# Attention stage of a fused attention and mixing kernel: another order of the instructions on every engine, and a few pieces moved between engines

## The edit

It touches the attention stage alone: the begin, and the slots that prepare a next half batch.

- Begin, loads: the six loads of the first chunks' gates are issued in another order and signal separately for a_re and a_im, and the gates of half batch (0, 1) are loaded ahead of q and k of half batch (0, 0).
- Begin, pieces: the order on PE, ACT, DVE and POOL is new. Of the first products of q and k some change places between DVE and POOL, the rounding of two angles goes from DVE to ACT, and the copies of outputs (copy_x) of chunks 0 and 1 from ACT to DVE.
- Slots: the order is new. In each, the rounding of the three angles (round_angle) goes from DVE to ACT, two copies of transposed k (copy_k) from DVE to ACT, and two copies of outputs (copy_x) from ACT to DVE. On ACT the rounding is an activation Identity with 12582912.0 as bias.
- PE gets a few waits in the begin, and the load of q and k waits for the state steps that read k as well as for the outputs.

```diff
             t, done, decay = ((qq, q_first, ta), (kk, k_first, tb))[of_k]
@@ -394,6 +399,8 @@
                 pe.wait_ge(tk_done[j], b * NC + c + 1)
                 if c > 0 or later(b):
                     pe.wait_ge(a_done, b * 2 * NC + 2 * (c - 1) + j + 1)
+                elif j == 1:
+                    pe.wait_ge(e_done, 2 * CP)
                 for n in range(HB):
                     cols = slice((j * HB + n) * P, (j * HB + n + 1) * P)
...
                     last = nc.tensor.matmul(bA[j][:, n * P:(n + 1) * P], kt[0:D2, cols], qt[0:D2, c % 2, cols],
@@ -403,6 +410,8 @@
             def state_step(b, c):
                 if c % CP == 0:
                     pe.wait_ge(v_in[c // CP], b * 16 + 16)
+                if not later(b) and c < CP:
+                    pe.wait_ge(k_first[c], 3)
                 if c > 0 or later(b):
                     pe.wait_ge(sn_done, b * (NC - 1) + c)
...
                 for h in range(H):
@@ -419,6 +428,8 @@
                     pe.wait_ge(s_done, b * (NC - 1) + c)
                 if (c > 0 or later(b)) and j == 0:
                     pe.wait_ge(x_done, b * NC + c)
+                elif j == 0:
+                    pe.wait_ge(e_done, 2 * (CP - 1))
                 pe.wait_ge(a_done, b * 2 * NC + 2 * c + 1 + j)
                 for n in range(j * HB // 2, (j + 1) * HB // 2):
...
                     outs = [bY[i * ROWS:i * ROWS + m, n * P:(n + 1) * P] for i, m in enumerate((ROWS, D))]
@@ -485,51 +496,51 @@
 
             def first():
                 pe.wait_ge(const, 6)
+                cumulate_logs(0, 0, 0)
                 cumulate_angles(0, 0, 0)
                 cumulate_angles(0, 0, 1)
-                cumulate_logs(0, 0, 0)
                 cumulate_logs(0, 0, 1)
                 cumulate_angles(0, 0, 2)
                 cumulate_logs(0, 0, 2)
                 transposes(0, 0, 0)
+                transposes(0, 0, 1)
                 cumulate_angles(0, 1, 0)
-                transposes(0, 0, 1)
                 transposes(0, 0, 2)
                 state_step(0, 0)
                 chunk_decays(0, 0)
-                cumulate_angles(0, 1, 1)
-                cumulate_logs(0, 1, 0)
                 scores(0, 0, 0)
                 transposes(0, 0, 3)
+                cumulate_angles(0, 1, 1)
+                transposes(0, 1, 0)
+                transposes(0, 1, 1)
...
 
@@ -542,49 +553,45 @@
                 if not stage_b:
                     last_slot(b, first)
                     return
+                state_step(b, first)
                 transposes(b, first + 1, 0)
+                scores(b, first, 0)
+                transposes(b, first + 1, 1)
                 if stage_b:
                     cumulate_angles(*stage_b, 0)
-                state_step(b, first)
-                transposes(b, first + 1, 1)
-                scores(b, first, 0)
-                if stage_b:
-                    cumulate_angles(*stage_b, 1)
                 transposes(b, first + 1, 2)
-                if stage_b:
-                    cumulate_logs(*stage_b, 0)
-                transposes(b, first + 1, 3)
-                if stage_b:
-                    cumulate_angles(*stage_b, 2)
-                    cumulate_logs(*stage_b, 1)
                 scores(b, first, 1)
                 outputs(b, first, 0)
                 if stage_b:
+                    cumulate_logs(*stage_b, 0)
+                    cumulate_angles(*stage_b, 1)
+                transposes(b, first + 1, 3)
+                transposes(b, first + 2, 0)
+                if stage_b:
+                    cumulate_logs(*stage_b, 1)
+                    cumulate_angles(*stage_b, 2)
+                outputs(b, first, 1)
+                if stage_b:
                     cumulate_logs(*stage_b, 2)
                 scores(b, first + 1, 0)
-                transposes(b, first + 2, 0)
+                state_step(b, first + 1)
                 transposes(b, first + 2, 1)
-                outputs(b, first, 1)
-                state_step(b, first + 1)
-                if stage_b:
-                    chunk_decays(*stage_b)
+                scores(b, first + 1, 1)
                 transposes(b, first + 2, 2)
                 outputs(b, first + 1, 0)
-                scores(b, first + 1, 1)
+                outputs(b, first + 1, 1)
+                transposes(b, first + 2, 3)
                 scores(b, first + 2, 0)
-                transposes(b, first + 2, 3)
-                outputs(b, first + 1, 1)
+                scores(b, first + 2, 1)
+                outputs(b, first + 2, 0)
+                outputs(b, first + 2, 1)
                 if r == 0:
                     state_step(b, first + 2)
                 if stage_b:
                     transposes(stage_b[0], stage_b[1] * CP, 0)
-                scores(b, first + 2, 1)
-                if stage_b:
                     transposes(stage_b[0], stage_b[1] * CP, 1)
+                    chunk_decays(*stage_b)
                     transposes(stage_b[0], stage_b[1] * CP, 2)
-                outputs(b, first + 2, 0)
-                outputs(b, first + 2, 1)
-                if stage_b:
                     transposes(stage_b[0], stage_b[1] * CP, 3)
 
...
             def log_re(b, r, j=None):
-                act.wait_ge(g_in[r] if j is None else g_first[j], b * 32 + 32)
+                if j is None:
+                    act.wait_ge(g_in[r], gates_in(b, r))
+                else:
+                    act.wait_ge(re_first[j], 16)
                 nc.scalar.activation(piece(ta, r, j), piece(re, r, j), ACT.Ln).then_inc(lr_done, 1)
...
+            def round_angle(b, r, j):
+
+                c = r * CP + j
+                act.wait_ge(f_ps, b * NC + c + 1)
+                if is_first(b, r) and j == 0:
+                    act.wait_ge(rmin_done, 1)
+                nc.scalar.activation(chunk(re, c), bF[:, 0:C], ACT.Identity, bias=bias[:, 2:3]).then_inc(rnd_done, 1)
+
             def absolutes(b, r, j=None):
...
                 act.wait_ge(frac_done, b * NC + CP * (r + 1) if j is None else j + 1)
@@ -914,76 +932,75 @@
                 act.wait_ge(const, 6)
                 log_re(0, 0, 0)
                 inverse_re(0, 0, 0)
+                log_tangent(0, 0, 0)
                 log_re(0, 0, 1)
+                log_re(0, 0, 2)
                 inverse_re(0, 0, 1)
-                log_re(0, 0, 2)
+                inverse_magnitude(0, 0, 0)
                 inverse_re(0, 0, 2)
-                log_tangent(0, 0, 0)
+                log_denominator(0, 0, 0)
                 angle_tables()
                 angle(0, 0, 0)
                 angle(0, 0, 1)
                 gate_tables()
                 log_tangent(0, 0, 1)
+                log_re(0, 1)
                 log_tangent(0, 0, 2)
-                inverse_magnitude(0, 0, 0)
-                log_denominator(0, 0, 0)
+                inverse_re(0, 1)
                 inverse_magnitude(0, 0, 1)
+                absolutes(0, 0, 0)
+                log_denominator(0, 0, 1)
                 inverse_magnitude(0, 0, 2)
-                log_denominator(0, 0, 1)
-                log_re(0, 1)
-                absolutes(0, 0, 0)
-                inverse_re(0, 1)
+                decays(0, 0, 0)
                 log_denominator(0, 0, 2)
-                decays(0, 0, 0)
-                decays(0, 0, 1)
                 angle_tables()
+                cosine(0, 0, 0)
                 angle(0, 0, 2)
                 sine(0, 0, 0)
-                absolutes(0, 0, 1)
-                cosine(0, 0, 0)
                 angle(0, 1)
                 gate_tables()
+                decays(0, 0, 1)
                 log_tangent(0, 1)
                 decays(0, 0, 2)
+                absolutes(0, 0, 1)
                 copy_q(0, 0, 0)
-                inverse_magnitude(0, 1)
                 absolutes(0, 0, 2)
-                log_denominator(0, 1)
                 angle_tables()
                 sine(0, 0, 1)
+                cosine(0, 0, 1)
                 sine(0, 0, 2)
-                cosine(0, 0, 1)
+                cosine(0, 0, 2)
                 copy_q(0, 0, 1)
-                cosine(0, 0, 2)
                 gate_tables()
+                inverse_magnitude(0, 1)
+                log_denominator(0, 1)
+                copy_q(0, 1, 0)
+                copy_q(0, 1, 1)
+                round_angle(0, 1, 1)
+                copy_k(0, 1, 0)
                 decays(0, 1, 0)
-                copy_k(0, 0, 1)
-                copy_q(0, 1, 0)
+                copy_k(0, 1, 1)
+                round_angle(0, 1, 2)
                 decays(0, 1, 1)
+                log_re(1, 0)
+                inverse_re(1, 0)
...
             def const_tri():
@@ -1043,44 +1060,48 @@
                 if not stage_b:
                     last_slot(b, first)
                     return
+                if stage_b:
+                    inverse_magnitude(*stage_b)
                 copy_q(b, first + 1, 0)
                 if stage_b:
-                    inverse_magnitude(*stage_b)
```

(268 more changed lines are left out.)

5 lines of the change are left out of this document (removed).

## What the kernel has to compute

```python
def _attn_ref(q, k, v, a_re, a_im):
    mag = np.sqrt(a_re * a_re + a_im * a_im)
    scale = np.minimum(mag, 0.999) / (mag + 1e-06)
    a_re_n, a_im_n = (a_re * scale, a_im * scale)
    ...
    for t in range(S):
        ar, ai = (a_re_n[:, :, t, :, None], a_im_n[:, :, t, :, None])
        new_re = ar * S_re - ai * S_im
        new_im = ar * S_im + ai * S_re
        kv = np.einsum('bhd,bhe->bhde', k[:, :, t], v[:, :, t])
        S_re, S_im = (new_re + kv, new_im)
        y[:, :, t] = np.einsum('bhd,bhde->bhe', q[:, :, t], S_re)
...
    # _moe_ref: theta = x @ w_theta; y = w_tok_r @ (x cos theta) + w_tok_i @ (x sin theta); u = x + y
    #           returns u + relu(u @ w_ch)
    # _moe2_ref: returns (sigmoid(5-tap causal convolution of x) * (x @ w_val)) @ w_out
```

## Baseline

| | us |
|---|---|
| median of 3 runs | 560.9 (559.88 to 561.37) |
| the profiled execution's own time | 559.58 |
| its span in the profile | 557.7 |
| PE (TensorE) busy | 522.6 (94%) |
| DVE (VectorE) busy | 396.9 (71%) |
| ACT (ScalarE) busy | 355.6 (64%) |
| POOL (GpSimd) busy | 236.6 (42%) |

### One profiled run, no edit

How to read it: one execution, slowest core, us unless ns; L and a number is a source line. 1 busy time by engine, 2 the same in 40 slices (tenths; PEclk the granted TensorE clock), 3 DMA queues, 4 the chain that set the end, 5 groups by cost and what they waited for, 6 DMA issues and landing times.

```text
span 557.7 us, 10158 instructions
## 1 busy us (share of the span) xinstructions
PE 522.6 (94%) x3738; PEld 483.9 (87%) x3738; DVE 396.9 (71%) x609; ACT 355.6 (64%) x584; POOL 236.6 (42%) x195
## 2 busy tenths in 40 slices
PE   1797899999999999999999999999999999999985
PEld 0466788888788888899999999999999999999985
DVE  4898999999899967688238983039971179940592
ACT  7997978888888875785227862237851167632343
POOL 1064080716354452862556532345540475322341
PEclk9799999999999999999999999999999999999998
DMA  9707959190918374010011010120100120101002
GB/s 226 197 2 302 231 187 229 35 254 10 248 36 219 94 175 149 9 33 12 1 35 51 1 42 1 44 85 2 42 1 0 49 78 0 43 1 42 2 0 90
DMA packets 63227, 45.46 MB, mean 82 GB/s; under 512 B 51152, under 2 KB 58064, under 8 KB 62928
## 3 DMA queue, kind: packets, MB, share of 16 engines
q1 hardware_dynamic: 63184, 44.91, 28.0%
HBM read 35.40 MB, written 9.44 MB: 80 GB/s over the span
## 4 chain that ended last, share of the span: by engine, by line
PE 77%; DVE 10%; ACT 5%; issue 3%; DMA 2%; SPq 2%; POOL 0%; DVEq 0%; ACTq 0%
PE bank L628 17%; PE bank L630 17%; PE bank L629 17%; PE bank L399 6%; PE bank L387 5%; PE bank L427 3%; PE bank L409 3%; PE bank L450 3%; PE bank L432 2%; DMA im<-a_im_dram 2%; DVE gate L1702 2%; PE bank L476 2%; PE bank L639 1%; DVE tb L1315 1%; ACT qt L892 1%
## 5 line engine op out<-in xcount | busy, mean ns | idle before, releaser
L1651 DVE TENSOR_TENSOR x<-bank,xt 128x384 f32<-128x384 f32 x24 | 13.4, 558 | 90.5 <-PE bank L630 90.5
L1873 POOL TENSOR_TENSOR qq<-qq,ta 128x384 f32<-128x384 f32 x21 | 31.9, 1528 | 93.4 <-ACT ta L867 35.8
L1670 DVE SCALAR_TENSOR_TENSOR gate<-x,cw,gate 128x384 f32<-128x384 f32 x72 | 56.4, 840 | 0.0
L1900 POOL TENSOR_TENSOR ul<-x,uh 128x384 fp32r<-128x384 f32 x24 | 23.9, 1016 | 73.5 <-ACT uh L1129 73.5
L399 PEld LDWEIGHTS bank<-qt,kt 96*128 96x128 f32 x384 | 47.2, 191 | 6.6 <-issue 3.4
L399 PE MATMUL bank<-qt,kt 96*128 96x128 f32 x384 | 50.8, 278 | 1.4 <-issue 1.4
L628 PE MATMUL bank<-wtrh,zch 128*128 128x384 f32 x144 | 48.3, 335 | 0.1
L629 PE MATMUL bank<-wtil,zsh 128*128 128x384 f32 x144 | 48.1, 334 | 0.0
L630 PE MATMUL bank<-wtih,zsl 128*128 128x384 f32 x144 | 48.1, 334 | 0.0
L629 PE MATMUL bank<-wtrl,zch 128*128 128x384 f32 x144 | 48.1, 334 | 0.0
L628 PE MATMUL bank<-wtih,zsh 128*128 128x384 f32 x144 | 48.1, 334 | 0.0
(11 more groups left out here) (193 smaller groups left out, 1647.8 us busy)
## 6 DMA issues: line engine op xcount, KB each, us to landing
kk<-k_dram SPq DMA_DIRECT2D x8, 576.0 KB, 5.2
qq<-q_dram SPq DMA_DIRECT2D x8, 576.0 KB, 7.2
vv<-v_dram SPq DMA_DIRECT2D x8, 576.0 KB, 6.4
x_dram<-gate SPq DMA_DIRECT2D x16, 288.0 KB, 4.4
xt<-x_dram SPq DMA_DIRECT2D x4, 1152.0 KB, 5.6
re<-a_re_dram SPq DMA_DIRECT2D x7, 576.0 KB, 3.8
im<-a_im_dram SPq DMA_DIRECT2D x7, 576.0 KB, 4.9
wtr<-w_tr_dram SPq DMA_DIRECT2D x1, 2304.0 KB, 9.9
```

What stands on the lines that cost most here:

```text
L1670: nc.vector.scalar_tensor_tensor(half(gatec, i), x2c[:, m, th * TH + n:th * TH + n + TH], cw[:, m, n:n + 1], half(gatec, i), ALU.mult, ALU ...
L1873: last = nc.gpsimd.tensor_tensor(qq[:, hs, 0, :], qq[:, hs, 0, :], one(ta, c), ALU.mult)
```

## Forecast, written ahead of the run

The prediction took TensorE to bound the steady slots and nothing to be full in the begin. Gains of 1.2 us in slots and 1.7 us in the begin made 560.9 - 2.9 = 558.0 us, range 553.8 to 561.6 us.

## Measured

Run time went up by 1.1%.

The changed kernel takes 566.37 us (median of 5, 565.77 to 569.38) against 560.9 us (559.88 to 562.25) for the kernel before beside it: slower by 1.09%, ratio 1.0109 with a 95% interval of 1.0085 to 1.0133. The profiled execution took 569.38 us (span 567.8 us), some 3 us over the median, so its sums are a little larger than the typical loss.

What follows compares the result with a forecast made beforehand.

Steps and rivals of the forecast that it cites:

- TensorE bounds the steady slots, and only the 1.3 us that it idles per pair of slots can be won: In the steady slots: of TensorE's 1.3 us idle per pair perhaps 0.4 us closes, 1.2 us over about three pairs.
- DVE gets 1.6 us lighter and ACT 1.5 us heavier in a slot, so neither becomes the bound by sum: In a slot: DVE falls 1.6 us from 24.9, ACT rises 1.5 us from 22.8; both near 24 of 26.5 us.
- The begin gains 1.7 us, about half of its wait of 3.6 us for an angle: In the begin: half of PE's 3.6 us wait for an angle that ACT computes late goes, 1.7 us.
- The strongest way to a loss is ACT, as its added roundings stand between PE's angle sums and ACT's decays: 563.4 us: In five steady slots: each waits 0.5 us more for ACT, begin gains nothing, 563.4 us; slower had chance 0.15.

## Afterwards

### Why the prediction was wrong

The forecast was a gain of 2.9 us, to 558.0 us; the changed kernel took 566.37 us beside 560.9 us.

**The main cause.** In each slot the new order puts the decay of the attention state on DVE, a small product of two SBUF tiles, beside the long product of k with the sines on POOL. There the decay takes 2.98 us instead of 0.55 us. The masks of the slot's last chunk stand right behind it on DVE and PE has nothing else to do in its order, so it waits: 11.8 us for masks from 62 to 235 us, 10.5 us of them behind such a decay, where before it had no such wait among its longest. With the POOL product cut to one head of 24 the changed kernel took 550.69 us instead of 566.37 us; the same cut on the kernel before gave only 3.1 us (560.78 to 557.7 us). With the product kept whole but issued in three pieces, the changed kernel took 556.42 us, and the kernel before did not move (ratio 1.0008, 0.9994 to 1.0023).

**TensorE bounds the steady slots, and only the 1.3 us that it idles per pair of slots can be won.** True as an upper bound for a gain, and of no use as a bound for a loss. PE's idle time in two slots rose from 1.34 us of 53 us to 4.29 us of 55 us.

**DVE gets 1.6 us lighter and ACT 1.5 us heavier in a slot, so neither becomes the bound by sum.** The step that failed. It priced the moved pieces, and took every piece that stayed on its engine at its old price. The moved ones were sized well enough: the copy of outputs takes 0.678 us on DVE (0.68 forecast), the rounding 0.581 us on ACT (about 0.5 us in the forecast's sum). But the decay stayed on DVE and took 2.4 us more in each of the six slots that prepare a next half batch, because of its new neighbour on another engine. The profile of the kernel before had the sign of it: the same line there ran from 542 ns over a median of 552 ns to 3890 ns, and its decay of the begin lies beside the POOL product:

```profile
44.85 3.81 POOL L1881 TENSOR_TENSOR kk<-kk,re 128x1152 f32<-128x1152 f32 x1 [0.43 <-ACT re L881]
46.08 2.99 DVE L1405 TENSOR_TENSOR st<-stn,dc 96x384 f32<-96x384 f32 x1
```

It ends at 49.07 us, 0.41 us after the POOL product. The sample of 3890 ns (at 228.72 us) lies beside another, longer POOL product (5.06 us from 227.13 us) and ends 0.42 us after that one. So a price of about 3 us for a decay early in this POOL product could be read before the change. Taken as 2.4 us more in each of six slots, it is 14.6 us of DVE time, of which 1.3 to 2.5 us a slot reach PE.

The Trainium skill, "SBUF — State Buffer", section "Who interferes with whom", says that a DVE instruction with two SBUF inputs contends with a GpSimd instruction that reads SBUF. Its section "SBUF: two separate sides" says that whichever starts first has the shared ports for its whole instruction and the other is fully blocked. The traces agree for the decay: it has two SBUF inputs and ends 0.40 us after the POOL product, while masks, copies and state sums, with an input in PSUM, keep 0.68, 0.68 and 0.54 us beside it. Which of two spans starts first does not always tell which is held; the last section has a case.

**The begin gains 1.7 us, about half of its wait of 3.6 us for an angle.** Half would be 1.8 us. That wait went down to 1.1 us, but others came (1.3 us for a product of q, 0.7 us for a copy of k), and the first angle sum of the next batch came at 62.64 us instead of 62.81 us. With the begin alone changed the kernel took 559.94 us beside 560.78 us, ratio 0.998 (0.9953 to 1.0006): a gain of 1.7 us is possible, not shown.

**The strongest way to a loss is ACT, as its added roundings stand between PE's angle sums and ACT's decays: 563.4 us.** The sign of this case was right, its cause was not, and the loss was larger. With the roundings back on DVE the changed kernel took 567.82 us, with the same 35.6 us of state decays.

**What the clock adds.** After the two longest waits of PE, 2.51 us and 2.44 us, the granted clock fell from its upper level (2.4 GHz) to the lower one (1.2 GHz). The windows of the changed kernel around the second wait:

```profile
164.00:166.60 2.60, 0.18 (x2) 0.00 (x1) 2.60 (x3) 2.57 (x3) 1.47 (x1) 1.00 0.00 0
166.60:170.00 3.40, 3.37 (x39) 3.04 (x39) 3.40 (x4) 0.55 (x1) 0.00 (x0) 0.70 0.00 0
170.00:174.00 4.00, 4.00 (x24) 3.85 (x24) 2.03 (x3) 1.08 (x2) 0.00 (x0) 0.50 0.66 224
```

PE had 0.18 us of work in the first of them, and the clock shows 0.70 and 0.50 in the next two; in the 3.1 us behind the other long wait it was 0.50 too. From 163 to 193.3 us the mean was 0.89, by estimate 30.3 us x 0.11 = 3.3 us of PE time at full clock lost in that slot; the two slots before it took 28.0 and 27.5 us.

The low clock is a part of this profile's loss, but a kernel with the same held decays lost as much without it. With the roundings back on DVE no wait for masks was longer than 1.6 us, the clock from 62 to 205 us was 1.00, and the kernel still took 567.82 us: PE was idle for 13.98 of those 143 us, against 11.36 us in the changed kernel and 5.07 us in the kernel before. Nor is the mean clock of an execution a price: with the POOL product in three pieces, executions at 0.986 and 0.996 took 556.13 and 556.16 us.

Cutting the POOL product to one head gave 12.6 us more on the changed kernel than on the kernel before (15.7 against 3.1 us). The waits for masks fell by 11.4 us with it (11.8 to 0.4 us). How much of the difference is clock was not measured apart.

**What the change was worth without the collision.** With the POOL product cut in both, the changed order is 7.0 us faster than the old one (550.69 against 557.7 us). With all the work done and the product in three pieces, it takes 0.992 of the kernel before, where the old order with the same pieces takes 1.0008. The forecast of a gain was no mistake about the order as such; it left out what two instructions on different engines do to each other.

### What to carry to other kernels

When an order of instructions changes, ask of each instruction on DVE with both inputs in SBUF which POOL instruction now runs beside it, and price it by a sample in the trace that had such a neighbour: 2.99 us here, not the median of 0.55 us. If the two must overlap, cut the long POOL instruction into pieces: three instead of one took the changed kernel from 566.4 to 556.4 us, and the same pieces made no measurable difference in the order whose slots had no such collision. Look also at the granted clock behind the longest waits of TensorE: after one of 2.44 us it was at 0.50 to 0.70 for the next 7.4 us.

### What the hardware showed that was not expected

- The POOL span is no measure of when it holds what it shares. In the steady slot shown it starts at 105.51 us, yet a DVE product of two SBUF tiles that starts at 106.08 us takes its usual 1.34 us. With only the begin changed, two of the same POOL products took 2.63 and 2.64 us, so 2.6 us is enough when nothing holds it. Counted back from its end at 109.92 us, the POOL product had what it needs from about 107.3 us, where that DVE product ends: by this estimate POOL was the one held there, and the decay that came next was held in its turn. The kernel before shows the same at less cost: its POOL product of 3.55 us starts at 104.80 us beside a DVE product that runs from 103.71 to 105.85 us.
- In three pieces the same POOL work took 5.66 us instead of 3.55 to 4.41 us, and the kernel still got 10 us faster: the length of one POOL instruction mattered, not POOL's total.
- Waits of PE of 2.44 and 2.51 us were followed by the lower clock, those of 1.34 to 1.48 us in the other slots of the same execution were not.
